# Sink products in quarters of the array, two low parts ahead of a gather, two logit bursts joined

## What was changed

The sink probabilities of a group's two blocks now stand in one tile, block 0 in rows 0 to 7 and block 1 in rows 64 to 71, and the sinks' values are loaded to both row halves. The value products of both blocks come first; then the group's four sink products follow, each in a quarter of the array (64 rows by 64 columns). For the second expert the first two low parts of w2 stand ahead of the third gather in GpSimd's queue, and ScalarE makes their high parts two steps earlier. In the last chunk the logit bursts after steps 3 and 7 are one burst after step 7.

```diff
@@ -208,7 +208,7 @@
         pn_sb = [sb(f"pn_sb{i}", [P, MID, 2], F32, att) for i in range(4)]
         pT_sb = [sb(f"pT_sb{i}", [P, 4 * P], F32, att) for i in range(4)]
 
-        sinkT_sb = [sb(f"sinkT_sb{i}", [P, P], F32, att) for i in range(4)]
+        sinkT_sb = [sb(f"sinkT_sb{i}", [P, P], F32, att) for i in range(2)]
         v_sink = [sb(f"v_sink{i}", [P, 2, D], F32, att) for i in range(2)]
         att.close()
 
@@ -378,8 +378,10 @@
                 if p == 0:
                     sp.wait_ge(v_sink_cleared, 2)
                 sp.dma_start(v_sb[par][:, :, :, :], v[p]).then_inc(v_in[par], 16)
-                for h in range(2):
-                    sp.dma_start(v_sink[par][h:2 * n_sink:2, h, :], v[p, 0:n_sink, 0, h, :]).then_inc(v_in[par], 16)
+                for a in range(2):
+                    for h in range(2):
+                        sp.dma_start(v_sink[par][a * D + h:a * D + 2 * n_sink:2, h, :], v[p, 0:n_sink, 0, h, :]
+                                     ).then_inc(v_in[par], 16)
 
             def load_ab(s):
                 f, r, KP = s % NF, raw_ab[s % 3], KD * P
@@ -513,7 +515,7 @@
             select(ident[:, :], ALU.not_equal, 1.0, 0, [[-1, P]], 1, ident_made)
             for i in range(2):
                 pool.memset(v_sink[i][:, :, :], 0.0).then_inc(v_sink_cleared, 1)
-            for i in range(4):
+            for i in range(2):
                 pool.memset(sinkT_sb[i][:, :], 0.0).then_inc(sinkT_cleared, 1)
             pool.memset(wg[:, :, :], 0.0).then_inc(wg_cleared, 1)
             pool.memset(mask_zero[:, :], 0.0).then_inc(cleared, 1)
@@ -637,8 +639,8 @@
             pool.memset(ge_rest[:, 0:1], 0.0).then_inc(gather_issued, 1)
             gather(1)
             low_w2(0, range(4))
+            low_w2(1, range(2))
             gather(2)
-            low_w2(1, range(2))
             pool.wait_ge(w1l_done, 2 * KD)
             low_w2(1, range(2, 4))
             for e in range(E):
@@ -827,8 +829,8 @@
                         act.wait_ge(h2l_done, KF * e)
                     act.activation(hT_rest[:, f, :], SUM_REST[n % 4], ACT.Relu).then_inc(h2r_done, 1)
                     act.activation(hTh[:, f, :], SUM[n % 4], ACT.Relu).then_inc(h2h_done, 1)
-                    if e == 0 and f >= KF - 2:
-                        high_w2(1, f - (KF - 2))
+                    if e == 0 and KF - 4 <= f < KF - 2:
+                        high_w2(1, f - (KF - 4))
                     if f % 2 == 1 and 1 <= e < E - 1:
                         high_w2(e + 1, f // 2)
                 if e + 1 < E:
@@ -886,13 +888,13 @@
                 if q % QPP == 0:
                     return
                 if q < QPP:
-                    dve.wait_ge(sinkT_cleared, 4)
+                    dve.wait_ge(sinkT_cleared, 2)
                 for a in range(2):
                     g = 2 * q + a
                     dve.wait_ge(sinkT_ready, sinks_before(q) + a + 1)
-                    if g >= 4:
-                        dve.wait_ge(pv_done, g - 3)
-                    dve.tensor_copy(sinkT_sb[g % 4][0:2 * n_sink, :], SINKS[a]).then_inc(sinkT_out, 1)
+                    if q >= 2:
+                        dve.wait_ge(pv_done, 2 * q - 2)
+                    dve.tensor_copy(sinkT_sb[q % 2][a * D:a * D + 2 * n_sink, :], SINKS[a]).then_inc(sinkT_out, 1)
 
             for q in range(QUADS + 4):
                 if 0 <= q - 1 < QUADS:
@@ -1264,13 +1266,26 @@
                                    start=True, stop=True, skip_group_check=True)
                 mm.then_inc(gateT_ready, 1)
 
-            def values(g):
+            def values(q):
+                for g in (2 * q, 2 * q + 1):
+                    mm = block_values(g)
+                    if q % QPP == 0:
+                        mm.then_inc(pv_done, 1)
+                if q % QPP > 0:
+                    pe.wait_ge(sinkT_out, sinks_before(q + 1))
+                    for a in range(2):
+                        g, of = 2 * q + a, slice(a * D, (a + 1) * D)
+                        for h in range(2):
+                            mm = pe.matmul(OB_[g % 2][D * h:D * (h + 1), 0:P], v_sink[g // QT % 2][of, h, :],
+                                           sinkT_sb[q % 2][of, :], start=False, stop=True, skip_group_check=True)
+                        mm.then_inc(pv_done, 1)
+
+            def block_values(g):
                 p, i = g // QT, g % QT
                 vv, t = v_sb[p % 2], pT_sb[g % 4]
                 lo, n, ns = keys(i)
-                pe.wait_ge(v_in[p % 2], 48 * (p // 2 + 1))
+                pe.wait_ge(v_in[p % 2], 80 * (p // 2 + 1))
                 pe.wait_ge(pT_out, g + 1)
-                pe.wait_ge(sinkT_out, sinks_before(g // 2 + 1))
                 if g >= 2:
                     pe.wait_ge(xl_done, g - 1)
                 for j in range(n):
@@ -1279,11 +1294,7 @@
                         mm = pe.matmul(OB_[g % 2][D * h:D * (h + 1), 0:P], vv[:, lo + j, h, :],
                                        t[:, (2 * h + j) * P:(2 * h + j + 1) * P], start=(j == 0),
                                        stop=(j == n - 1 and not ns), skip_group_check=True)
-                if ns:
-                    for h in range(2):
-                        mm = pe.matmul(OB_[g % 2][D * h:D * (h + 1), 0:P], v_sink[p % 2][:, h, :], sinkT_sb[g % 4][:, :],
-                                       start=False, stop=True, skip_group_check=True)
-                mm.then_inc(pv_done, 1)
+                return mm
 
             KP = KD * P
 
@@ -1348,8 +1359,7 @@
                     turn(2 * q - 3)
                     turn_sinks(q - 2)
                 if 0 <= q - 3 < QUADS:
-                    values(2 * q - 6)
-                    values(2 * q - 5)
+                    values(q - 3)
                 if q >= QUADS:
 
                     gated_half((q - QUADS) // 2, (q - QUADS) % 2)
@@ -1357,15 +1367,15 @@
             def logit_part(s):
 
                 c, f = s // NF, s % NF
-                each = FG if c == NC - 1 else NF
-                if f % each != each - 1:
+                first = 0 if c < NC - 1 or f < NF - 1 else NF - FG
+                if f != NF - 1 and not (c == NC - 1 and f == NF - FG - 1):
                     return
                 pe.wait_ge(hm_done, s + 1)
                 if c == 0:
                     pe.wait_ge(wog_in, 16 * NF)
-                if f == each - 1 and c >= 2:
+                if first == 0 and c >= 2:
                     pe.wait_ge(LT_out, c - 1)
-                for i in range(f - each + 1, f + 1):
+                for i in range(first, f + 1):
                     j = i % FG
                     mm = pe.matmul(LT_[c % 2][j * TILE:(j + 1) * TILE, 0:C], wog[:, i, :], hid[:, i, C * c:C * (c + 1)],
                                    start=(i < FG), stop=(i >= NF - FG), skip_group_check=True)
```

## The computation

```python
keep = is_sink | in_window                       # n_sink 4, window 128; 2 x 8 heads, 768 positions, 64 wide
scores = np.where(keep, scale * (q @ k.T), -1e9)
a = exp(scores - max); a = a / (sum(a) + 1e-9)
x = (a @ v)                                      # to 1536 x 512
x = ((x @ w_a) * (x @ w_b)) @ w_out              # 512 -> 1536 -> 512
logits = x @ w_gate                              # 1536 x 8
# greedy by logit, capacity 192 per expert, then for each expert e:
out[mask] = relu(x[mask] @ w1[e]) @ w2[e]        # 512 -> 1024 -> 512
```

## The kernel as it stood

| | before |
|---|---|
| time, median of 3 runs | 610.49 us (610.28 to 610.84) |
| the profiled execution's time, its span | 610.54 us, 608.8 us |
| PE busy | 594.9 us (98%) |
| DVE busy | 416.6 us (68%) |
| ACT busy | 289.7 us (48%) |
| POOL busy | 322.3 us (53%) |

### One profiled run, no edit

The page is one execution under the profiler, slowest core; times in us unless marked ns, Lnnn a source line. Parts: engine busy times, 40 slices in busy tenths (PEclk is TensorE's granted clock), DMA queues, the critical chain, the costliest instruction groups (busy, mean ns, idle before and its releaser), DMA issues.

```text
span 608.8 us, 13262 instructions
## 1 busy us (share of the span) xinstructions
PE 594.9 (98%) x4696; PEld 507.5 (83%) x4696; DVE 416.6 (68%) x1326; ACT 289.7 (48%) x692; POOL 322.3 (53%) x281
## 2 busy tenths in 40 slices
PE   8999999999999999999999999999999999999995
PEld 6777778999999899889978877777777889888894
DVE  4767661332256539989889998889857767667670
ACT  5999973433323332422313224243437765667540
POOL 8677663554465555535456662000096786667741
PEclk9999999999999999999999999999999999999998
DMA  8324291655654474465114151413569677886400
GB/s 284 113 83 156 83 325 50 132 115 109 185 161 138 123 196 134 138 165 151 36 45 148 53 191 39 154 53 98 198 241 382 217 226 248 303 280 245 159 27 27
DMA packets 97984, 94.50 MB, mean 155 GB/s; under 512 B 26312, under 2 KB 75752, under 8 KB 97280
## 3 DMA queue, kind: packets, MB, share of 16 engines
q1 hardware_dynamic: 95584, 86.96, 45.8%
q0 software_dynamic: 2048, 6.29, 3.2%
q10 hardware_dynamic: 288, 0.41, 0.2%
HBM read 87.25 MB, written 6.39 MB: 154 GB/s over the span
## 4 chain that ended last, share of the span: by engine, by line
PE 82%; DVE 13%; issue 1%; ACT 1%; DMA 1%; POOL 1%; SPq 0%; ACTq 0%; DVEq 0%; POOLq 0%
PE bank L1412 14%; PE bank L1292 11%; PE bank L1293 10%; PE bank L1294 10%; PE bank L1509 8%; PE bank L1532 4%; PE bank L1241 4%; PE bank L1225 4%; PE bank L1511 4%; PE bank L1279 4%; DVE ge L955 2%; DVE ge L957 2%; PE bank L1305 2%; PE bank L1450 1%; DVE ge L973 1%
## 5 line engine op out<-in xcount | busy, mean ns | idle before, releaser
L561 POOL TENSOR_TENSOR wl_ab<-raw_ab,wh_ab 128x1024 fp32r<-128x1024 f32 x46 | 110.3, 2398 | 106.9 <-ACT wh_ab L676 106.9
L1292 PE MATMUL bank<-xh,wh_ab 128*128 128x384 f32 x384 | 130.4, 340 | 1.4 <-DVE hid L1001 1.3
L1294 PE MATMUL bank<-xh,wl_ab 128*128 128x384 f32 x384 | 128.5, 335 | 0.0
L1293 PE MATMUL bank<-xl,wh_ab 128*128 128x384 f32 x384 | 128.4, 334 | 0.0
L676 ACT ACTIVATE wh_ab<-raw_ab 128x1024 fp32r<-128x1024 f32 x46 | 48.8, 1061 | 138.0 <-PE bank L1294 134.8
L632 POOL TENSOR_TENSOR w2l<-w_raw,w2h 128x1024 fp32r<-128x1024 f32 x32 | 75.7, 2392 | 35.9 <-DVE w1l L1110 35.7
L1001 DVE TENSOR_TENSOR hid<-hid,bank 128x384 f32<-128x384 f32 x48 | 26.6, 554 | 82.1 <-ACT hid L692 82.1
L1292 PEld LDWEIGHTS bank<-xh,wh_ab 128*128 128x128 f32 x384 | 72.1, 188 | 8.5 <-issue 7.8
L1509 PE MATMUL bank<-xg,w1h 128*128 128x384 f32 x256 | 73.6, 359 | 0.8 <-issue 0.6
L1293 PEld LDWEIGHTS bank<-xl,wh_ab 128*128 128x128 f32 x384 | 72.1, 188 | 0.0
L1294 PEld LDWEIGHTS bank<-xh,wl_ab 128*128 128x128 f32 x384 | 72.1, 188 | 0.0
(11 more groups left out here) (163 smaller groups left out, 1217.8 us busy)
## 6 DMA issues: line engine op xcount, KB each, us to landing
w_sb<-in_moe_w_dram SPq DMA_DIRECT2D x8, 2048.0 KB, 8.2
w_raw<-in_moe_w_dram SPq DMA_DIRECT2D x32, 512.0 KB, 7.2
raw_ab<-in_moe_w_a_dram SPq DMA_DIRECT2D x48, 256.0 KB, 3.2
raw_ab<-in_moe_w_b_dram SPq DMA_DIRECT2D x48, 256.0 KB, 3.6
raw_out<-in_moe_w_out_dram SPq DMA_DIRECT2D x24, 256.0 KB, 2.7
lb<-logit_rows SPq DMA_DIRECT2D x4, 1536.0 KB, 6.5
v_sb<-in_v_dram SPq DMA_DIRECT2D x8, 384.0 KB
woT<-in_moe_w_outT_dram SPq DMA_DIRECT2D x1, 3072.0 KB, 12.9
```

Source lines behind the costliest of these rows:

```text
L561: pool.tensor_tensor(wl_ab[s % 2][:, :], raw_ab[s % 3][:, :], wh_ab[s % 2][:, :].bitcast(F32), ALU.subtract).then_inc(abl_done, 1)
L1292: pe.matmul(dst, lh, rh, start=first, stop=False)
L1293: pe.matmul(dst, lh, rl, start=False, stop=False)
L1294: return pe.matmul(dst, ll, rh, start=False, stop=last)
```

## On the chip

Change in run time: -0.51%.

| | before | after |
|---|---|---|
| time, median | 610.32 us (610.13 to 610.84) | 607.39 us (607.31 to 607.77) |
| ratio, 95% interval | | 0.9949 (0.9938 to 0.9960) |
| the profiled execution's time, its span | 610.54 us, 608.8 us | 607.39 us, 605.7 us |
| mean granted TensorE clock | 0.997 | 0.997 |

The kernel became 2.93 us faster. The two traces, laid side by side at points that both have, show where. The starts are worked out from the chains and timelines; "gained" is before minus after.

The account below looks back on a forecast made before the run. In attention TensorE looked gapless, but ScalarE, nearly as full, was to cap its saving. Attention 1.2, joined burst 0.2 and second expert 0.8 summed to 2.2 us, giving 608.3 us, range 606.8 to 609.7.

Parts of the forecast that it names:

- The saving on TensorE: Attention: a group's eight sink instructions in quarters take 0.22 us, not 0.44; 3.5 us saved over 16 of 24 groups.
- The feared way: Attention: accumulating quarters of two banks don't overlap, sink products take 0.86 us a group, 616.2 us; chance of slower 0.05.
- What reaches the end of attention: Attention: of TensorE's 3.5 us, ScalarE lets through about 1.1, plus about 0.1 in the last groups.
- It counts only until ScalarE is full: Attention: TensorE's saving counts only until ScalarE's 1.1 us of idle time, busy 53.89 of 55.00 us, is used up.
- The second expert: Second expert: GpSimd's subtractions moved ahead of the gather end TensorE's 0.63 us stand and slower products; 0.8 us back.
- GpSimd's subtractions were to end before VectorE's low parts start: Second expert: GpSimd's two subtractions start at about 457.3 us and end near 462.1, before VectorE's low parts.
- The rival, that ScalarE's earlier high parts bring the gain: Second expert, from a follow-up run's forecast: ScalarE reaching w1 high parts earlier gains 0.9 us, 609.4 us; no chance given.
- The joined burst: Joining two logit bursts saves one change of array shape, with the wait at it about 0.2 us.
- Small loads: Four more small loads a pair should not show in the time.
- The sum: Whole kernel: attention 1.2, joined burst 0.2 and second expert 0.8 add to 2.2 us, so 608.3 us.

Follow-up runs that it names:

- the light kernel: Kernel after, ScalarE's row sums left out and set to 1: 606.16 us; with sink transposes earlier in every third round too, 605.80 us.
- the expert part alone: Kernel before plus the second expert's two low w2 parts ahead of the third gather and their high parts two steps earlier: 609.38 us, ratio 0.9987.

## Afterwards

### Why the prediction was right, and where its sizes were off

The change made the kernel 2.93 us faster (610.32 to 607.39 us, ratio 0.9949, interval 0.9938 to 0.9960), where 2.2 us were forecast. The main cause is attention, which ends 1.6 to 1.7 us earlier because the sink products of a group take a quarter of the array each; 1.5 of it is left in the second chunk of the gated layer (152.85 to 151.37 us). The second cause, 0.9 us, is that GpSimd's subtractions stand less in the way of VectorE's in the second expert. The joined logit burst gives 0.3 to 0.4. The two traces show 3.1 us in all; 0.46 of it is a weight load near 220 us that landed late in the trace of before and in time in that of after, and it can't be put down to the change.

- **The saving on TensorE, forecast 0.22 us a group: right.** Eight sink instructions went from 0.44 us to 0.38, 0.16 of it the change of array shape, and the scores behind them from 1.04 to 0.88. The feared way, quarters that don't overlap when they add to two banks, didn't come: eight instructions of 128 columns in quarters took 0.22 us net of the change of shape, half of what they took in halves of the array.
- **What reaches the end of attention, forecast 1.2 us: mis-sized; measured 1.56 at the first gated product and 1.68 behind the last group.** The forecast took ScalarE's idle time, 1.1 us, from the window of 27 to 82 us, and let that be the bound for all 24 groups. From 14 to 84 us ScalarE idled 2.06 us before and 0.65 after: 1.41 were there to take. With the quarters alone, VectorE's first gated product comes 1.46 us earlier.
- **"It counts only until ScalarE is full": right for this kernel, incomplete as a reason.** After the change ScalarE is busy for 54.86 of 55 us. But with ScalarE freed of its row sums in both kernels, the change gained no more in attention (1.08 us) than with a full ScalarE (1.63, both at VectorE's first gated product), and the whole time still differed by 2.96 us. Behind ScalarE stands a second limit, the scores' wait for VectorE's copies of the sink probabilities: with the sink transposes earlier in every third round attention ended 0.42 us earlier in the light kernel, and 0.06 later in the one with full ScalarE. In the light kernel three of seven such scores still took 1.24 to 1.25 us against 1.03 to 1.04 in the others, so this limit was only half removed; whether it holds all of the rest was not tested.
- **The second expert, forecast 0.8 us: right in size and in the wait, measured 0.91** between the transposes for the second and third expert (20.09 us before, 19.18 after). This part alone took 609.38 us, with the load near 220 us in time in its trace. **One step missed: GpSimd's subtractions were to end before VectorE's low parts start.** In the kernel after they end at 460.22 us and VectorE starts at 459.35, since ScalarE's earlier high parts let VectorE start earlier too; its first two low parts take 3.08 us, where two alone take 2.35. This was enough to end TensorE's stand of 0.63 us. VectorE's first low part ended 1.08 to 1.10 us after the end of GpSimd's second subtraction in every kernel traced, however early it had started: it took 2.79 us in the kernel before, 3.40 with the quarters alone, 1.95 in the kernel after, against 1.21 when nothing ran beside it. The rival, that ScalarE's earlier high parts bring the gain, fell: with these alone VectorE started 0.98 us earlier, ended at the same time, and the kernel took 610.60 us.
- **The joined burst, forecast 0.2 us as one change of shape: under-sized.** It gives 0.34 in its own trace (609.92 us alone, an interval that holds no change): one burst of 1.43 us replaces two of 0.78, which is 0.13, and one product behind a burst fewer is slowed, which is 0.2.
- **Small loads, forecast as four more a pair: a misreading.** The change has two more a pair, four instead of two. What they cost was not measured by itself.
- **The sum took the parts as independent, and they are not.** Alone they gave 0.51, 0.94 and 0.40 us, 1.85 in all against 2.93 together. In the trace with the quarters alone VectorE reached its low part 1.99 us earlier and GpSimd its subtraction only 1.40 us earlier, so VectorE was held longer, and the second expert took 20.70 us instead of 20.09. That is 0.6 us of the missing 1.1; the other 0.5 are not settled. The spans of the traced executions are 1.4, 1.3 and 0.4 us shorter than that of before, 3.1 in all, as with the full change, so nothing is missing among them. But the one with the quarters alone was the shortest of eleven, 0.7 us below their median. The weight load near 220 us (0.46 us, in time even where the code ahead of it was unchanged) was in time in two of these three traces and may be a part of it; whether it was in the executions without a trace is not known.

The Trainium skill's page SBUF — State Buffer, section SBUF: two separate sides, says that VectorE with two inputs in SBUF and a GpSimd instruction that reads SBUF exclude each other for a whole instruction, and do not share bandwidth. The runs agree: VectorE's subtraction ended 1.1 us after the end of GpSimd's each time, with 1.21 us of its own work to do.

### What to carry to other kernels

An engine's idle time bounds what a faster neighbour can give, but sum it over the whole stage, and expect a second limit close behind the first in a tuned pipeline: here freeing ScalarE did not raise what the change gained. Where VectorE and GpSimd both subtract out of SBUF, the question is not how much they overlap but when GpSimd's row of subtractions ends; order the engine with slack so that it is over, or nearly, when the critical one starts. And a gain upstream moves engines by different amounts, so a part that shortened the second expert by 0.9 us alone (20.09 to 19.18) shortened it by 1.5 beside another (20.70 to 19.18): time such parts together as well as apart. Last, compare a traced execution with the times of the others before its gain is believed.

### What the runs showed of the hardware that was not expected

VectorE's subtraction was held even by one of GpSimd's that started after it. With ScalarE's high parts earlier and GpSimd's order as before, it started at 461.68 us, while GpSimd's first subtraction ran and 0.33 us before its second; it took 3.81 us and ended 1.09 us after the second, so it had waited for both.

GpSimd can be held as well, at a gather. The issue of an indirect transfer on GpSimd took 0.96 us with no VectorE subtraction beside it, and 1.76 us beside one (the third gather of the kernel after, at 460.37 us; 1.77 with the expert part alone, 0.96 in the kernel before for the same gather, and 1.65 for a later one of the kernel before, at 483.04 us, that had a subtraction beside it). It cost nothing here, since the rows were wanted some 14 us later. VectorE's subtractions with one input in PSUM were not held: in the kernel after four of them took 1.38 us in the second expert, where GpSimd subtracted beside them, and 1.38 us in the third, where it didn't.
